# Folding the softmax sums with fp32r halves instead of fp32, in a kernel of attention and an MLP

### Which function is being tuned?

```python
# q, k, v: 4 batches x 12 heads x 448 positions x 64
scores = cap * np.tanh(q @ k.T / sqrt(64) / cap)
attn = np.exp(scores - scores.max(-1, keepdims=True))
attn = attn / (attn.sum(-1, keepdims=True) + 1e-9)
x = (attn @ v)                      # heads side by side: 1792 tokens x 768
h = x @ w_in                        # 768 x 1024
sm = softmax(h)
solu = h * sm
ln = (solu - mean(solu)) / sqrt(var(solu) + 1e-6) * g_ln
out = ln @ w_out                    # 1024 x 768
```

### Which lines change?

For pairs from 6 on, VectorE writes the pair's sums as two fp32r halves (the rounded value, and the rest), laid side by side so that each of the two fold matmuls takes 28 columns instead of 14; the matmuls use an fp32r copy of the fold matrix, which GpSimd makes once at the start. The two halves of the result lie side by side in PSUM, and VectorE adds them in one more instruction before the inversion. The folds of the first six pairs are as they were. The count of VectorE's steps (`inv_steps`) follows the extra step.

```diff
+        fold_r = sb("fold_r", [128, 3 * D], F32R)
+        part_halves = sb("part_halves", [128, 2, 2, BLOCKS], F32R)
...
+        def inv_steps(n):
+            return 3 * (n + 1) + max(0, n + 1 - PLAIN)
...
+            pool.wait_ge(fold_set, 6)
+            pool.tensor_scalar(fold_r[:, :], fold[:, :], 1.0, 1.0, ALU.mult, ALU.mult).then_inc(fold_set, 1)
...
# sum_pair(n)
+                halved = n >= PLAIN
                 dve.tensor_reduce(part_sum[:, :], tile_sum[:, :, :].rearrange("p g b -> p b g"), AX.X,
-                                  ALU.add).then_inc(part_ready, 1)
+                                  ALU.add).then_inc(part_step if halved else part_ready, 1)
+                if halved:
+                    both = part_sum[:, :].rearrange("p (e b) -> p e b", e=2)
+                    dve.wait_ge(part_step, 2 * (n - PLAIN) + 1)
+                    dve.tensor_scalar(part_halves[:, :, 0, :], both, 1.0, None, ALU.mult).then_inc(part_step, 1)
+                    dve.wait_ge(part_step, 2 * (n - PLAIN) + 2)
+                    dve.tensor_tensor(part_halves[:, :, 1, :], both, f32(part_halves[:, :, 0, :]),
+                                      ALU.subtract).then_inc(part_ready, 1)
...
# invert(n)
+                done = inv_steps(n)
                 dve.wait_ge(fold_done, n + 1)
-                dve.tensor_scalar(inv[:, :], pv_ps[:, S:S + BLOCKS], sum_eps, None, ALU.add).then_inc(inv_step, 1)
-                dve.wait_ge(inv_step, 3 * n + 1)
+                if n < PLAIN:
+                    dve.tensor_scalar(inv[:, :], pv_ps[:, S:S + BLOCKS], sum_eps, None, ALU.add).then_inc(inv_step, 1)
+                else:
+                    dve.tensor_reduce(inv[:, :], pv_ps[:, S:S + 2 * BLOCKS].rearrange("p (h b) -> p b h", h=2), AX.X,
+                                      ALU.add).then_inc(inv_step, 1)
+                    dve.wait_ge(inv_step, done - 3)
+                    dve.tensor_scalar(inv[:, :], inv[:, :], sum_eps, None, ALU.add).then_inc(inv_step, 1)
+                dve.wait_ge(inv_step, done - 2)
                 dve.reciprocal(inv[:, :], inv[:, :]).then_inc(inv_step, 1)
...
# fold_sums(n)
                 if n == 0:
-                    pe.wait_ge(fold_set, 6)
-                dst = pv_ps[:, S:S + BLOCKS]
-                pe.matmul(dst, fold[:, D:3 * D], part_sum[:, 0:BLOCKS], start=True, stop=False)
-                pe.matmul(dst, fold[:, 0:2 * D], part_sum[:, BLOCKS:2 * BLOCKS], start=False,
-                          stop=True).then_inc(fold_done, 1)
+                    pe.wait_ge(fold_set, 7)
+                if n < PLAIN:
+                    dst = pv_ps[:, S:S + BLOCKS]
+                    pe.matmul(dst, fold[:, D:3 * D], part_sum[:, 0:BLOCKS], start=True, stop=False)
+                    last = pe.matmul(dst, fold[:, 0:2 * D], part_sum[:, BLOCKS:2 * BLOCKS], start=False, stop=True)
+                else:
+                    dst = pv_ps[:, S:S + 2 * BLOCKS]
+                    a, b = (part_halves[:, e, :, :].rearrange("p h b -> p (h b)") for e in range(2))
+                    pe.matmul(dst, fold_r[:, D:3 * D], a, start=True, stop=False)
+                    last = pe.matmul(dst, fold_r[:, 0:2 * D], b, start=False, stop=True)
+                last.then_inc(fold_done, 1)
```

More of the change, by code:

```diff
@@ L151, in build @@
         tile_summed = sem("tile_summed")
+        part_step = sem("part_step")
         part_ready = sem("part_ready")
@@ L530, in sum_pair @@
                     dve.wait_ge(fold_done, n)
+                halved = n >= PLAIN
                 dve.tensor_reduce(part_sum[:, :], tile_sum[:, :, :].rearrange("p g b -> p b g"), AX.X,
-                                  ALU.add).then_inc(part_ready, 1)
+                                  ALU.add).then_inc(part_step if halved else part_ready, 1)
[6 more added lines that the diff above has]
+                                      ALU.subtract).then_inc(part_ready, 1)
             def invert(n):
+                done = inv_steps(n)
                 dve.wait_ge(fold_done, n + 1)
-                dve.tensor_scalar(inv[:, :], pv_ps[:, S:S + BLOCKS], sum_eps, None, ALU.add).then_inc(inv_step, 1)
-                dve.wait_ge(inv_step, 3 * n + 1)
+                if n < PLAIN:
[6 more added lines that the diff above has]
+                dve.wait_ge(inv_step, done - 2)
                 dve.reciprocal(inv[:, :], inv[:, :]).then_inc(inv_step, 1)
-                dve.wait_ge(inv_step, 3 * n + 2)
+                dve.wait_ge(inv_step, done - 1)
                 dve.transpose(inv_rows[:, :].rearrange("p (b j) -> p b j", j=32),
@@ L551, in scale_x @@
                     dve.wait_ge(x_split, 5)
-                dve.wait_ge(inv_step, 3 * n + 3)
+                dve.wait_ge(inv_step, inv_steps(n))
                 dve.tensor_tensor(x_pair(n), pv_ps[:, 0:S], inv_rows[:, :], ALU.mult).then_inc(x_ready, 1)
```

### Where does the old version spend its time?

How to read it: one execution, slowest core, us unless ns; L and a number is a source line. 1 busy time by engine, 2 the same in 40 slices (tenths; PEclk the granted TensorE clock), 3 DMA queues, 4 the chain that set the end, 5 groups by cost and what they waited for, 6 DMA issues and landing times.

```text
span 446.7 us, 6003 instructions
## 1 busy us (share of the span) xinstructions
PE 427.7 (96%) x2152; PEld 318.1 (71%) x2152; DVE 271.2 (61%) x425; ACT 255.1 (57%) x291; POOL 183.2 (41%) x209
## 2 busy tenths in 40 slices
PE   5799988997999999999999999999999999999997
PEld 1333455764776768777787877877877878889997
DVE  6787978968455846556565556565665631554440
ACT  5999876665866666466554656667556611122211
POOL 2086854487553673560735508346080003220000
PEclk9999998998999999999999999999999999999999
DMA  8745541443233322231322313223210001001001
GB/s 260 198 145 172 150 141 58 131 140 101 79 103 105 107 76 61 81 100 38 101 62 81 97 33 101 74 79 101 62 40 18 18 19 37 0 0 37 18 37 53
DMA packets 25758, 36.97 MB, mean 83 GB/s; under 512 B 4224, under 2 KB 23936, under 8 KB 25728
## 3 DMA queue, kind: packets, MB, share of 16 engines
q1 hardware_dynamic: 25440, 36.36, 26.7%
q10 hardware_dynamic: 288, 0.23, 0.2%
HBM read 31.07 MB, written 5.51 MB: 82 GB/s over the span
## 4 chain that ended last, share of the span: by engine, by line
PE 80%; DVE 8%; POOL 4%; issue 4%; ACT 3%; DMA 1%; POOLq 0%; DVEq 0%; ACTq 0%
PE pv_ps L693 14%; PE out_ps L759 7%; PE h_ps L727 7%; PE out_ps L761 7%; PE out_ps L760 7%; PE h_ps L729 6%; PE h_ps L728 6%; PE s_ps L681 6%; PE s_ps L682 6%; PE s_ps L739 3%; DVE tile_sum L524 2%; ACT p L419 2%; PE s_ps L727 2%; PE s_ps L728 2%; PE s_ps L729 2%
## 5 line engine op out<-in xcount | busy, mean ns | idle before, releaser
L419 ACT ACTIVATE p<-s_ps,cap_sb 112x896 f32<-112x896 f32 x96 | 96.4, 1004 | 79.5 <-PE s_ps L682 73.4
L524 DVE TRANSPOSE_TENSOR_REDUCE tile_sum<-p 128x28 f32<-128x896 f32 x96 | 105.1, 1103 | 39.4 <-ACT p L425 39.1
L425 ACT ACTIVATE p<-p,cap_sb 112x896 f32<-112x896 f32 x96 | 109.1, 1137 | 3.0
L693 PE MATMUL pv_ps<-p,v 112*64 112x448 f32 x384 | 78.6, 552 | 1.8 <-issue 1.8
L759 PE MATMUL out_ps<-wout_hi,lnt_lo 128*128 128x384 f32 x176 | 61.3, 348 | 2.5 <-DVE wout_lo L562 2.3
L761 PE MATMUL out_ps<-wout_hi,lnt_hi 128*128 128x384 f32 x176 | 59.5, 338 | 0.0
L760 PE MATMUL out_ps<-wout_lo,lnt_hi 128*128 128x384 f32 x176 | 59.4, 338 | 0.0
L693 PEld LDWEIGHTS pv_ps<-p,v 112*64 112x64 f32 x384 | 26.0, 138 | 45.5 <-issue 44.6
L727 PE MATMUL h_ps<-win_hi,x_lo 128*128 128x512 f32 x132 | 55.5, 420 | 2.5 <-POOL x_lo L366 2.0
L681 PE MATMUL s_ps<-q_mix,k_lo 128*112 128x448 f32 x144 | 53.6, 372 | 1.7 <-ACT p L419 1.5
L356 POOL TENSOR_TENSOR x_lo<-x_ring,x_hi 128x768 fp32r<-128x768 f32 x12 | 22.1, 1842 | 78.4 <-ACT x_hi L433 71.7
(11 more groups left out here) (96 smaller groups left out, 636.2 us busy)
## 6 DMA issues: line engine op xcount, KB each, us to landing
q_raw<-qT SPq DMA_DIRECT2D x72, 112.0 KB, 2.5
k_raw<-kT SPq DMA_DIRECT2D x72, 112.0 KB, 2.6
v<-vP SPq DMA_DIRECT2D x48, 112.0 KB, 2.3
out<-out_rows SPq DMA_DIRECT2D x28, 192.0 KB, 1.9
solu<-w_in SPq DMA_DIRECT2D x6, 512.0 KB, 3.6
out_rows<-w_out SPq DMA_DIRECT2D x8, 384.0 KB, 3.2
x_ring<-qT SPq DMA_DIRECT2D x6, 224.0 KB, 3.8
x_ring<-kT SPq DMA_DIRECT2D x5, 224.0 KB, 4.5
```

Source lines behind the costliest of these rows:

```text
L419: act.activation(p[group % PROBS][0:QT, :, :], score_bank(group)[0:QT, :, 0:S], ACT.Tanh, scale=cap_sb[0:QT, 3:4]).then_inc(tanh_done, 1)
L425: act.activation(rows, rows, ACT.Exp, bias=cap_sb[0:QT, 4:5], scale=cap_sb[0:QT, 1:2]).then_inc(exp_done, 1)
L524: dve.tensor_reduce(tile_sum[:, g, :], p[group % PROBS][:, :, :].rearrange("p e (b j) -> p (e b) j", j=32), AX.X, ALU.add, apply_transpose ...
L693: last = pe.matmul(pv_ps[e * D:(e + 1) * D, 0:S], v[n % 2][:, e, g, :], probs[0:QT, e, :], start=(g == 0), stop=(g == NQ - 1))
```

### How fast was the old version?

| | before |
|---|---|
| time, median of 3 runs | 450.18 us (449.21 to 450.30) |
| profiled execution: time, span | 448.46 us, 446.7 us |
| TensorE matmul busy | 427.7 us (96%) |
| VectorE busy | 271.2 us (61%) |
| ScalarE busy | 255.1 us (57%) |
| GpSimd busy | 183.2 us (41%) |
| chain that ended last | PE 80%, DVE 8%, POOL 4%, issue 4%, ACT 3% |

### What was predicted before the run?

TensorE, busy for 96% of the span from 110 to 370 us, was taken as the bound. Shorter folds (-2.8 us) and VectorE's cost (+0.4 us) gave -2.4 us, so 447.7 us, range 446.0 to 449.6.

### Did it help?

Change in run time: -0.57%.

| | before | after |
|---|---|---|
| time, median of 11 runs each, side by side | 449.18 us (445.85 to 450.30) | 445.65 us (443.71 to 448.76) |
| ratio, 95% interval | | 0.9943 (0.9922 to 0.9963) |

By the ratio the change makes the kernel 0.57% faster, which is 2.6 us of the 450.18 us of before. The next fence is the head of the page of the kernel after.

The account below looks back on a forecast made before the run.

Parts of the forecast that it names:

- The mechanism: From 110 to 370 us TensorE is never free, so what a fold takes there is paid in full.
- The saving of one fold: On TensorE, two passes instead of four per changed pair save 0.13 to 0.22 us a pair.
- The count of folds that are paid: Of 18 changed pairs, 16 fold while TensorE is never free, saving 2.1 to 3.5 us, likeliest 2.8.
- VectorE's extra work: Three small operations and a fence a pair on VectorE, 14 us in all, mostly free; 0.4 us shows.
- the forecast inversion: Before the first output matmul, VectorE's inversion, longer by about 0.3 us, extends TensorE's 2.3 us wait at 104.6 us.
- The way to the other side: Two fp32r fold matmuls cost TensorE as much as four passes; VectorE adds 0.8 us, 451.0 us; chance of slower 0.08.

Follow-up runs that it names:

- VectorE's part alone: Against the kernel before, VectorE splits the sums and does the extra add, TensorE folds unsplit sums in fp32; 448.65 us against 447.68, ratio 1.0018.

### Why the prediction came out as it did

The main cause of the 0.57% is that the fold of a pair's softmax sums takes TensorE 0.12 us instead of 0.35 us, and that this counts for the twelve pairs from 12 on, whose folds lie behind 160 us, where TensorE is busy without a gap (190.0 of 190 us from 160 to 350 us). With the change made for those twelve alone the ratio was 0.9945, against 0.9943 and 0.9957 for the whole change in two comparisons; with the change made for pairs 6 to 11 alone it was 1.0010 (0.9992 to 1.0029).

- **The forecast of 2.4 us less, 447.7 us.** The ratio 0.9943 on the 450.18 us it started from is 447.6 us (450.18 - 2.4 is 447.8, not 447.7). The median of the changed kernel, 445.65 us, stands 2.0 us lower: 1.0 us because the kernel before ran at 449.18 us beside it, and the rest because the two medians lie further apart than the ratio says.
- **The mechanism, right in the late pairs.** It was said that TensorE sets the pace and that a fold's time on it is paid in full. With both fp32 folds issued twice from pair 6 on, the kernel took 6.7 us more (454.30 against 447.68 us), and each step from one late fold to the next grew by 0.45 us, about the 0.44 us that the added passes take. With the short folds alone and nothing added to VectorE (the sums only rounded, their low halves left out) it took 2.8 us less (444.90 against 447.68 us).
- **The saving of one fold, too small.** It was put at 0.13 to 0.22 us, likeliest 0.175, from the mean spacing of two passes. In the chain of waits it is 0.23 us, and by the distance between late folds 0.21 us. A pass costs 0.11 us, except the first of a fold, which lies hidden behind the scores before it. Four passes are then 0.02 + 3 x 0.11 = 0.35 us, and two are 0.01 + 0.11 = 0.12 us. So the one step to mend is to take away the passes that are paid, and not half of the sum. The Trainium skill, page "TensorE: Matmul & The Clock Gate", section "LDWEIGHTS (loading the stationary operand)", puts a weight load at the number of its columns over 1.2 in ns, by which 128 columns are estimated at 107 ns. The spacing in the trace agrees: 0.11 us a pass, with 14 columns and with 28; the record of one load lasts 0.19 us.
- **The count of folds that are paid, too large; this is the step that failed.** The prediction had TensorE never free from 110 us on, and so 16 folds. But from 115 to 160 us TensorE was busy for 43.9 us of 45 even before, with two waits for ScalarE's tanh, and a wait takes up what is saved in front of it. With the change the folds of pairs 8 to 11 save 0.21 us each, 0.8 us in all, while the distance from the start of pair 8's fold to that of pair 12's went only from 56.73 to 56.66 us and the waits for tanh from 0.9 to 1.9 us. VectorE's longer inversion had a part in this, since it makes ScalarE 0.3 us late for the last of these waits: with the short folds and nothing added to VectorE, the distance was 56.29 us. From pair 12's fold to pair 23's it fell from 197.61 to 195.32 us, which is 0.21 us for each of 11 folds. So 16 x 0.175 = 2.8 us was forecast and 12 x 0.21 = 2.5 us came: two errors that nearly cancel, so that the closeness of the sum was luck.
- **VectorE's extra work, about right.** 14 us were forecast and 16.8 us measured, nearly all of it without cost. It was to cost 0.3 us by a longer inversion ahead of the first output matmul, and 0.1 us at the end. With VectorE's part alone the kernel took 448.65 against 447.68 us, by the ratio 0.8 us more with an interval from 0.04 to 1.5 us. The traces place it early. Between the scaling of pair 4's x and that of pair 8's, in the six traces whose mean clock there is 0.97, lie 52.96 and 53.20 us without the early halves and 53.81 to 54.25 us with them; and with VectorE's part alone the folds of pairs 8 and 12 lie 0.2 us further apart. Of the first part the forecast inversion is 0.2 to 0.4 us: from the maximum of h to the scaling of pair 7's x VectorE takes 7.05 us without the halves and 7.27 to 7.43 us with them, and 8.08 us in the one trace where an addition of 14 columns took 1.04 instead of 0.23 us. What makes up the rest was not isolated. At the end nothing was lost: the wait for the last pair's x went from 0.5 to 0.2 us, and one for ScalarE from 0.2 to 0.4 us.
- **The way to the other side, refuted.** Two fp32r matmuls were to cost as much as four passes, each with a full weight load exposed. One load is exposed, and the other is hidden behind the scores: the two hold 0.12 us where the four passes held 0.35 us.

### What carries over to other kernels?

A busy share of 96%, or of 43.9 us in 45, is not a stretch without waits. Before you count a saving once per repetition, list the bottleneck engine's waits by place, and count only the repetitions with no wait behind them that the other engine ends at its own time. Then look at whether the work you move to the other engine makes such a wait longer. For tiny matmuls like these, of 14 and 28 columns with weights of their own, count passes (0.11 us each here) and not columns, and leave out the one that the matmul before it hides.

### What was not expected of the hardware?

A VectorE operation on a few columns took more than four times as long while GpSimd was at work. Rounding 28 columns took 180 ns at best, 834 ns at worst, and over 300 ns in 7 of 18 pairs. In each of these seven a GpSimd operation was under way when the rounding started, and the rounding ended 0.03 to 0.04 us behind it; of the eleven short ones one started so, 0.08 us before the GpSimd operation ended. One of the slow ones in the kernel after, with GpSimd's operations around it (start us, us, engine, line):

```profile
151.84 1.15 POOL L334 TENSOR_TENSOR k_lo<-k_raw,k_hi 128x448 fp32r<-128x448 f32 x1
151.86 0.35 DVE L541 TENSOR_REDUCE part_sum<-tile_sum 128x28 f32<-128x112 f32 x1
152.25 0.77 DVE L546 TENSOR_SCALAR part_halves<-part_sum 128x28 fp32r<-128x28 f32 x1
153.05 0.19 DVE L548 TENSOR_TENSOR part_halves<-part_sum,part_halves 128x28 fp32r<-128x28 f32 x1
153.06 1.20 POOL L340 TENSOR_TENSOR q_mix<-q_raw,q_mix 64x448 fp32r<-64x448 f32 x1
```

The rounding starts at 152.25 us and ends at 153.02 us, just behind the GpSimd operation, which ends at 152.99 us. The reduction before it, under the same GpSimd operation, took its usual 0.35 us. The Trainium skill, page "SBUF — State Buffer", section "SBUF: two separate sides", says that VectorE and GpSimd share a pair of ports as an exclusive lock, held for a whole instruction, which some VectorE operations need. The seven rows agree for this one operation; no run here took GpSimd's work away.
